# Names in blocks of 64, places summed over the experts, and a first routing written apart

### Which function is being tuned?

```python
def _moe_ref(x, w_gate, w1, w2):
    cap = N // E
    logits = x @ w_gate
    for idx in np.argsort(-logits.flatten()):
        tok, e = int(idx) // E, int(idx) % E
        if assigned[tok] >= 0 or counts[e] >= cap:
            continue
        assigned[tok] = e
        counts[e] += 1
    for e in range(E):
        mask = assigned == e
        out[mask] = np.maximum(x[mask] @ w1[e], 0.0) @ w2[e]

def _moe2_ref(x, w_in, w_out):
    h = x @ w_in
    return (h * np.clip(h + 3.0, 0.0, 6.0) / 6.0) @ w_out
```

### Which lines change?

- The one-hot `at_q` is 64 wide, not 128. A slot is split into a block (of 64) and a place within it; `names` has six blocks for three tiles of 128, and each token tile sends its names by two matmuls, one to partitions 0 to 63 and one to 64 to 127 of the result.
- Places are multiplied by the candidates and summed over experts first, and the result is then compared with the own expert's limit on 24 elements; `own_limit` is computed for each routing. The update of `not_run` is a function of its own, called later in the first routing.
- The first routing has code of its own: of 24 tiles, 16 are counted in pairs and the last eight one by one into the first half of the counts, so that `rest` can be taken before these are counted; the products for `names` are done by GpSimd.
- `w_out` is allocated ahead of the attention's buffers; its loads are where they were.

```diff
-        self.to_127, self.tile_no = sb("to_127", [128, 128], BF16), sb("tile_no", [128, TILES])
-        self.part_no, self.third_no = sb("part_no", [128, 1]), sb("third_no", [128, ET])
+        self.to_Q, self.tile_no = sb("to_Q", [128, Q], BF16), sb("tile_no", [128, TILES])
+        self.part_no, self.block_at = sb("part_no", [128, 1]), sb("block_at", [128, BLOCKS])
...
-        at_q = sb("at_q", [128, TILES, 128], BF16)
-        above = at_q[:, 0:TILES // 2, :].rearrange("p t (h j) -> p (t h) j", h=2)
+        at_q = sb("at_q", [128, TILES, Q], BF16)
+        assert J == Q
+        above = at_q
...
+            def name_first():
+                over_block = [128, TILES, BLOCKS]
+                pool.wait_ge(first_block, 1)
+                pool.tensor_tensor(names[:, :, 0, :], at_block[:, :, :], tile_no[:, :].unsqueeze(2).to_broadcast(over_block),
+                                   ALU.mult).then_inc(first_names, 1)
+                pool.tensor_scalar(names[:, :, 1, :], at_block[:, :, :], part_no[:, 0:1], None, ALU.mult).then_inc(first_names, 1)
+
+            name_first()
...
+            def limits(e):
+
+                link(dve.tensor_tensor(open_logits[:, :, :], choice[:, :, :], tile_wide(limit[:, :]), ALU.mult))
+                link(dve.tensor_reduce(own_limit[:, :], open_logits[:, :, :], AX.X, ALU.add))
...
+            def leave(e):
+
                 link(dve.scalar_tensor_tensor(not_run[:, :], not_run[:, :], pick[:, 0:1], not_run[:, :], ALU.not_equal, ALU.mult))
...
             def assign(e):
 
                 link(dve.tensor_tensor(flat(place), flat(upto), W, ALU.add))
-                link(dve.tensor_tensor(flat(got), flat(place), ect(limit[:, :]), ALU.is_lt))
-                link(dve.tensor_tensor(flat(got), flat(got), flat(cand), ALU.mult))
-                link(dve.tensor_tensor(flat(place), flat(place), flat(got), ALU.mult))
+                link(dve.tensor_tensor(flat(place), flat(place), flat(cand), ALU.mult))
                 link(dve.tensor_reduce(slot_add[:, :], place[:, :, :, :].rearrange("p e c t -> p t (e c)"), AX.X, ALU.add))
-                link(dve.tensor_tensor(slot[:, :], slot[:, :], slot_add[:, :], ALU.add))
+                link(dve.tensor_tensor(held[:, :], slot_add[:, :], own_limit[:, :], ALU.is_lt))
+                link(dve.tensor_tensor(held[:, :], held[:, :], slot_add[:, :], ALU.mult))
+                link(dve.tensor_tensor(slot[:, :], slot[:, :], held[:, :], ALU.add))
...
             def name(e):
 
-                over_t = [128, TILES, ET]
+                over_block = [128, TILES, BLOCKS]
                 link(dve.tensor_scalar(slot_i[:, :], slot[:, :], pick_base[:, 0:1], None, ALU.subtract))
-                link(dve.tensor_scalar(slot_q[:, :], slot_i[:, :], 127, None, ALU.bitwise_and))
-                link(dve.tensor_scalar(slot_t[:, :], slot_i[:, :], 7, None, ALU.logical_shift_right))
+                link(dve.tensor_scalar(slot_q[:, :], slot_i[:, :], Q - 1, None, ALU.bitwise_and))
                 link(dve.tensor_copy(q_f[:, :], slot_q[:, :]))
-                link(dve.tensor_copy(t_f[:, :], slot_t[:, :]))
-                link(dve.tensor_tensor(at_t[:, :, :], tables.third_no[:, :].unsqueeze(1).to_broadcast(over_t),
-                                       t_f[:, :].unsqueeze(2).to_broadcast(over_t), ALU.is_equal))
-                link(dve.tensor_tensor(names[:, :, 0, :], at_t[:, :, :], tile_no[:, :].unsqueeze(2).to_broadcast(over_t), ALU.mult))
-                link(dve.tensor_scalar(names[:, :, 1, :], at_t[:, :, :], part_no[:, 0:1], None, ALU.mult))
+                link(dve.scalar_tensor_tensor(block_f[:, :], slot[:, :], pick_base[:, 0:1], q_f[:, :], ALU.subtract, ALU.subtract))
+                link(dve.tensor_tensor(at_block[:, :, :], tables.block_at[:, :].unsqueeze(1).to_broadcast(over_block),
+                                       block_f[:, :].unsqueeze(2).to_broadcast(over_block), ALU.is_equal))
+                link(dve.tensor_tensor(names[:, :, 0, :], at_block[:, :, :], tile_no[:, :].unsqueeze(2).to_broadcast(over_block), ALU.mult))
+                link(dve.tensor_scalar(names[:, :, 1, :], at_block[:, :, :], part_no[:, 0:1], None, ALU.mult))
 
             def name_q(e, half):
...
-                shape = [128, TILES // 2, 128]
-                dve.tensor_tensor(at_q[:, tiles, :], to_127[:, :].unsqueeze(1).to_broadcast(shape),
+                shape = [128, TILES // 2, Q]
+                dve.tensor_tensor(at_q[:, tiles, :], to_Q[:, :].unsqueeze(1).to_broadcast(shape),
                                   q_f[:, tiles].unsqueeze(2).to_broadcast(shape), ALU.is_equal).then_inc(names_ready, 1)
...
+            def first_cuts(r):
+                dve.tensor_scalar(cuts[:, :], one_to_J[:, :], steps[:, r:r + 1], low[:, r:r + 1], ALU.mult, ALU.add).then_inc(first_cut, 1)
+                dve.wait_ge(first_cut, r + 1)
+                for tiles in (PAIRED, SINGLE):
+                    shape = [128, tiles.stop - tiles.start, J]
+                    dve.tensor_tensor(above[:, tiles, :], value[:, tiles].unsqueeze(2).to_broadcast(shape),
+                                      cuts[:, :].unsqueeze(1).to_broadcast(shape), ALU.is_ge).then_inc(above_ready, 1)
+
+            def first_full(r):
+                dve.wait_ge(pairs_counted, r + 1)
+                link(dve.tensor_tensor(rest[:, :], need[J:2 * J, :], counts[r][J:2 * J, E:2 * E], ALU.subtract))
+                dve.wait_ge(counted, r + 1)
+                link(dve.tensor_tensor(full_of[:, :], counts[r][0:J, 0:E], rest[:, :], ALU.is_ge))
+                dve.tensor_reduce(full[0:J, :], full_of[:, :], AX.X, ALU.max).then_inc(full_ready, 1)
+
+            def own_limits(e, last):
+                if not last:
+                    link(dve.tensor_tensor(open_logits[:, :, :], choice[:, :, :], tile_wide(limit[:, :]), ALU.mult))
+                else:
+                    link(dve.tensor_reduce(own_limit[:, :], open_logits[:, :, :], AX.X, ALU.add))
+
             for r in range(ROUNDS):
-                find_full(-1, r)
+                first_cuts(r)
+                first_full(r)
+                if r < 2:
+                    own_limits(-1, r == 1)
                 narrow(-1, r)
-                if r + 1 < ROUNDS:
-                    cut(-1, r + 1)
             candidates(-1)
             close(-1)
             assign(-1)
-            name(-1)
+            link(dve.tensor_scalar(slot_i[:, :], slot[:, :], pick_base[:, 0:1], None, ALU.subtract))
+            link(dve.tensor_scalar(slot_q[:, :], slot_i[:, :], Q - 1, None, ALU.bitwise_and))
+            link(dve.tensor_copy(q_f[:, :], slot_q[:, :]))
+            link(dve.scalar_tensor_tensor(block_f[:, :], slot[:, :], pick_base[:, 0:1], q_f[:, :], ALU.subtract, ALU.subtract))
+            over_block = [128, TILES, BLOCKS]
+            dve.tensor_tensor(at_block[:, :, :], tables.block_at[:, :].unsqueeze(1).to_broadcast(over_block),
+                              block_f[:, :].unsqueeze(2).to_broadcast(over_block), ALU.is_equal).then_inc(first_block, 1)
             name_q(-1, 0)
             name_q(-1, 1)
+            leave(-1)
             split(-1, 0)
             take_ids(-1)
             split(-1, 1)
             update(-1)
...
             update(-1)
             choose(0)
             cut(0, 0)
+            limits(0)
...
                     if g == LOCATE_AT:
                         close(e)
+                        leave(e)
...
                         cut(e + 1, 0)
+                        limits(e + 1)
...
-                    last = pe.matmul(ids_ps, at_q[:, t, :], names[:, t, :, :].rearrange("p c t -> p (c t)"),
-                                     start=(t == 0), stop=(t == TILES - 1))
+                    for side in range(SIDES):
+                        last = pe.matmul(ids_ps[side * Q:side * Q + Q, :], at_q[:, t, :], names[:, t, :, side * ET:side * ET + ET],
+                                         start=(t == 0), stop=(t == TILES - 1), skip_group_check=True)
...
+            def count_first(r):
+                pe.wait_ge(above_ready, 2 * r + 1)
+                for t in range(PAIRED.start, PAIRED.stop, 2):
+                    last = pe.matmul(counts[r], above[:, t:t + 2, :].rearrange("p t j -> p (t j)"),
+                                     choice[:, t:t + 2, :].rearrange("p t e -> p (t e)"),
+                                     start=(t == 0), stop=(t == PAIRED.stop - 2), skip_group_check=True)
+                last.then_inc(pairs_counted, 1)
+                for t in range(SINGLE.start, TILES):
+                    if t == SINGLE.start:
+                        pe.wait_ge(above_ready, 2 * r + 2)
+                    last = pe.matmul(counts[r][0:J, 0:E], above[:, t, :], choice[:, t, :],
+                                     start=False, stop=(t == TILES - 1), skip_group_check=True)
+                last.then_inc(counted, 1)
+
             for r in range(ROUNDS):
-                count(-1, r)
+                count_first(r)
```

(55 more changed lines are left out.)

### What did one profiled run look like?

The page is one execution under the profiler, slowest core; times in us unless marked ns, Lnnn a source line. Parts: engine busy times, 40 slices in busy tenths (PEclk is TensorE's granted clock), DMA queues, the critical chain, the costliest instruction groups (busy, mean ns, idle before and its releaser), DMA issues.

```text
span 844.7 us, 17496 instructions
## 1 busy us (share of the span) xinstructions
PE 791.2 (94%) x6242; PEld 754.6 (89%) x6242; DVE 590.7 (70%) x1125; ACT 354.2 (42%) x783; POOL 290.9 (34%) x305
## 2 busy tenths in 40 slices
PE   5999999239999999999999999999999999999996
PEld 4999987128899999999999999999999999999996
DVE  7999998787688658756866676677667766873211
ACT  4888886014434333423352334234423432343332
POOL 4344442002455313611351245035403531362133
PEclk9999999559999999999999999999999999999998
DMA  8566661024223101300230032012201210131000
GB/s 303 204 239 229 232 236 62 19 79 154 71 76 103 53 0 50 121 35 0 74 102 28 0 107 88 9 50 72 83 0 50 88 67 0 50 102 54 1 1 29
DMA packets 22407, 70.15 MB, mean 83 GB/s; under 512 B 2912, under 2 KB 9312, under 8 KB 22368
## 3 DMA queue, kind: packets, MB, share of 16 engines
q1 hardware_dynamic: 19296, 60.18, 20.5%
q0 software_dynamic: 3072, 9.44, 3.4%
HBM read 60.17 MB, written 9.44 MB: 82 GB/s over the span
## 4 chain that ended last, share of the span: by engine, by line
PE 73%; DVE 6%; issue 1%; POOL 1%; DMA 0%; ACT 0%; POOLq 0%; DVEq 0%; ACTq 0%
PE ps L1082 24%; PE ps L1086 23%; PE ps L1083 23%; PE ps L1043 1%; DVE at_q L844 1%; PE ps L1074 1%; DVE at_q L933 1%; PE ps L1065 0%; DMA rows<-x_rows,gather_ids 0%; DVE got L902 0%; POOL out L744 0%; POOL act_lo L730 0%; POOL w_out_lo L708 0%; DVE slot_add L905 0%; DVE cuts L841 0%
## 5 line engine op out<-in xcount | busy, mean ns | idle before, releaser
L730 POOL TENSOR_TENSOR act_lo<-gate,act_hi 128x384 fp32r<-128x384 f32 x128 | 152.7, 1193 | 348.4 <-ACT act_hi L799 348.1
L794 ACT ACTIVATE gate<-ps,three 128x384 f32<-128x384 f32 x128 | 74.5, 582 | 229.3 <-PE ps L1086 184.6
L1000 DVE SCALAR_TENSOR_TENSOR gate<-gate,ps 128x384 f32<-128x384 f32 x128 | 70.5, 552 | 95.8 <-ACT gate L794 93.1
L1082 PE MATMUL ps<-yT_hi,w_in_hi 128*128 128x384 f32 x384 | 133.4, 347 | 0.8 <-DVE gate L1000 0.8
L1082 PE MATMUL ps<-w_out_hi,act_hi 128*128 128x384 f32 x384 | 129.8, 338 | 0.0
L1083 PE MATMUL ps<-yT_hi,w_in_lo 128*128 128x384 f32 x384 | 129.4, 337 | 0.0
L1083 PE MATMUL ps<-w_out_lo,act_hi 128*128 128x384 f32 x384 | 128.5, 335 | 0.0
L1086 PE MATMUL ps<-yT_lo,w_in_hi 128*128 128x384 f32 x384 | 88.5, 338 | 0.0
L1086 PE MATMUL ps<-w_out_hi,act_lo 128*128 128x384 f32 x384 | 88.2, 337 | 0.1
L780 ACT ACTIVATE act_hi<-ps 128x384 fp32r<-128x384 f32 x64 | 31.5, 492 | 134.1 <-PE ps L1086 133.1
L984 DVE SCALAR_TENSOR_TENSOR act_lo<-ps,act_hi 128x384 fp32r<-128x384 f32 x64 | 35.5, 555 | 72.6 <-ACT act_hi L780 72.6
(11 more groups left out here) (182 smaller groups left out, 1547.6 us busy)
## 6 DMA issues: line engine op xcount, KB each, us to landing
raw<-in_w SPq DMA_DIRECT2D x48, 512.0 KB, 3.3
attn_wrk<-in_wrk SPq DMA_DIRECT2D x24, 770.5 KB, 4.5
attn_v<-in_v SPq DMA_DIRECT2D x24, 192.0 KB, 4.5
x_rows<-attn_x SPq DMA_DIRECT2D x24, 192.0 KB, 1.9
raw<-in_w_in SPq DMA_DIRECT2D x6, 512.0 KB, 5.3
raw<-in_w_out SPq DMA_DIRECT2D x6, 512.0 KB, 3.7
rows<-x_rows,gather_ids POOLq DMA_INDIRECT x24, 3.1
out<-rows,scatter_ids POOLq DMA_INDIRECT x24, 2.6
```

What stands on the lines that cost most here:

```text
L730: pool.tensor_tensor(act[1][:, (H1 + g) % 3, :], gate[:, g % 2, :], act[0][:, (H1 + g) % 3, :].bitcast(F32), ALU.subtract).then_inc(g_lo, 1)
L794: act_.activation(gate[:, g % 2, :], mid[g % 2], ACT.Relu, bias=three[:, 0:1]).then_inc(gate_relu, 1)
L1000: dve.scalar_tensor_tensor(gate[:, g % 2, :], gate[:, g % 2, :], 6.0, mid[g % 2], ALU.min, ALU.mult).then_inc(gate_ready, 1)
L1082: pe.matmul(out_, weights_hi, data_hi, start=start, stop=False)
```

### How fast was the old version?

| | before |
|---|---|
| time, median of 3 | 847.43 us (847.37 to 847.79) |
| profiled execution | 846.4 us, span 844.7 us |
| TensorE matmul busy | 791.2 us (94%), 6242 instructions |
| VectorE busy | 590.7 us (70%) |
| GpSimd busy | 290.9 us (34%) |
| share of the chain that ended last | TensorE 73%, VectorE 6% |
| mean granted TensorE clock | 0.973 of full speed |

### What happened to the run time?

Slower: a run takes 0.68% more time than it did.

| | before | after |
|---|---|---|
| time, median | 847.4 us (846.14 to 847.79, 4 runs) | 853.54 us (852.98 to 853.58, 4 runs) |
| profiled execution | 846.4 us, span 844.7 us | 852.98 us, span 851.3 us |
| TensorE matmul busy | 791.2 us, 6242 instructions | 800.4 us, 6454 instructions |
| VectorE busy | 590.7 us | 582.1 us |
| mean granted TensorE clock | 0.973 | 0.976 |

The ratio is 1.0068, 95% interval 1.0053 to 1.0084: 5.8 us slower by the ratio, 6.1 us by the medians. VectorE has 8.6 us less to do, and the kernel still takes longer.

What follows compares the result with a forecast made beforehand. It took TensorE to set the pace after the first routing, and the chain through VectorE within it. 847.4 - 3.0 (first routing) + 4.4 (name matmuls) = 848.8 us; it predicted 848.6, range 845.0 to 850.8.

Steps and rivals of the forecast that it cites:

- VectorE's shorter work there lies off the path: In the loop's seven experts: VectorE's reduced work was taken not to affect the time, so no gain or cost was counted.
- The doubled name matmuls: In the loop: 48 matmuls for 24 in each of seven experts, each new one 26 ns, +4.4 us in all.
- its way to the faster side: In the loop: the two 64-column halves overlap in the array, the loop pays below 1 us, kernel at 845.2 us.
- The first routing, -3.0 us: First routing: -2.5 us from its chain and -0.5 from the five rounds, so the gathers move up by 3.0 us.
- the narrower comparisons: First routing: the 128-wide comparison halves, from 3.42 to 1.7 us, -1.7 us.
- the wait ahead of the ids: First routing: waiting for GpSimd, estimated at 0.4 us and included in the chain's -2.5 us.
- GpSimd's two products: First routing: two naming operations go to GpSimd, ending some 1.8 us after the block comparison, about when the comparisons do.
- The five rounds: First routing: each hides `rest` behind the single tiles' matmuls, -0.15 us each, less 0.2 for the own limits: -0.5 us.

### Why was the prediction wrong?

The kernel became 5.8 us slower by the ratio (1.0068, interval 1.0053 to 1.0084; medians 847.4 and 853.54 us); the forecast was 848.6 us, with 845.0 to 850.8 as its range. The main cause is one that it did not count: two small VectorE operations in the loop, which compute each token's own limit, were put behind the first cut of the next routing, in the step where VectorE has the least time to spare. With these two moved one step ahead, into idle time of VectorE, and nothing else changed, the kernel took 848.51 us, and the time from the first transpose to the end fell by 3.7 us; added alone to the kernel before, they raised it from 846.16 to 851.57 us, of which 4.1 us is in the same places, the ends of the seven experts; of the rest, 1.5 us is in expert 0 in the profiled execution, where the clock fell once more. They are the largest single cost, 3.5 us, beside 2.5 us for the names and some 2 us for slightly slower products. With the two operations moved and `w_out` back at its old place, the kernel took 846.95 us beside 847.64 of the kernel before.

Point by point:

- "VectorE's shorter work there lies off the path": this is the step that failed. VectorE is 70% busy on average, but near the end of each expert there is a step (14 of its gated layer pair) with a gate, a cut, two comparisons and a split, 4.45 us from gate to gate in a loop whose step is 3.15 us. The result that TensorE needs next was ready only 0.77 us ahead of its use. With the own limits it is 5.64 us from gate to gate (0.86 for themselves, 0.33 as the split now runs beside a GpSimd operation), ScalarE's `act_hi` comes later, and TensorE stands still for 0.5 us in each of seven experts: the stretch at the end of an expert grows from 3.23 to 3.75 us, 3.55 us in all. The forecast judged the loop by the sum of VectorE's work, which fell; it priced the own limits in the first routing alone, and put them at nothing in the loop.
- The doubled name matmuls, priced at 26 ns each or +4.4 us: mis-sized. 48 hold TensorE 0.86 us where 24 held it 0.62, a pitch of 16 ns, and the stretch ahead of them is 0.11 us longer: 0.36 per expert, 2.5 us over seven. The overlap that the forecast named as its way to the faster side is there in part.
- The first routing, -3.0 us: it gave -1.5. From the choice of the expert to the ids it is -2.0 instead of -2.5: the narrower comparisons took 2.06 us and not 1.7, and the wait ahead of the ids, estimated at 0.4 us, was 0.54. That wait came about in another way than said: GpSimd's two products took 2.4 us and not 1.8, TensorE started 0.6 us after the comparisons, and its 48 matmuls took 1.45 us at a granted clock of 0.5, so that they were done 2.0 us after the comparisons and not 0.7. The five rounds were to give 0.5 and cost 0.8: eight single tiles take 0.59 us for the 0.33 of six pairs, more than hiding `rest` brings, and the own limits are not hidden in two of the rounds either. The rest of the gain, 0.3 us, lies between the ids and the transposes.
- Not forecast: expert 0 became 1.16 us shorter. Its routing had made TensorE wait for candidates and names before (a stretch of 2.52 us where 1.56 is usual), and the shorter placing and naming removed that.
- Not forecast: the allocation. With `w_out` back at its old place the kernel was 1.8 us shorter from the first transpose on, all in the products with `w_in`, which had moved with it. But those were not slower in the changed kernel than before the change (25.74 us per expert, 25.79 before, 25.52 with `w_out` back), so this is a gain that could be had and no part of the loss. The products with `w_out` are 0.02 us longer per stretch in the changed kernel, some 2 us over all experts, and this did not come back with the place of `w_out`. What makes these slower is not shown. That tile places set the time of the `w_in` products is argued from kernels in which TensorE's work there is the same; which address matters for which operand stays open, and `w_in`'s own place doesn't decide it alone, as it is the same in the kernels with 25.79 and 25.52 us.

The changed kernel gives this sum, from the first cut on: -1.5 in the first routing, -1.2 in expert 0, +3.5 for the own limits, +2.2 for the names in experts 1 to 6, and +2.3 for the slightly slower products, which is what remains and is mostly those with `w_out`: 5.3 us, of a span that is 6.6 us longer. The other 1.3 us are in the attention, whose end comes between 152.5 and 154.4 us in executions of kernels that compute it in the same way. The late end goes with a later rise of TensorE's clock near the start: sixteen matmuls at 16 us take 2.08 us in the four late executions and 1.16 in the four early ones. Both executions of the changed kernel that were profiled had it late.

### What carries over to other kernels?

An engine that is idle a third of the time can still be the one with no slack in a particular step. Before an operation is added off the critical path, look at the step where it goes: the time between the two operations of that engine which feed the bottleneck, against the bottleneck's step, and put it where the engine's row shows idle time (here one step earlier, worth 3.7 us of 847). An operation's length there is not fixed either: 0.31 or 1.05 us for the same one, the longer beside a GpSimd operation. When buffers are reallocated along with a change, undo that alone once: here it was worth 1.8 us, though the change had lost nothing by it in those products.

### What did the runs show of the hardware?

- Loading 64 stationary columns of bf16, time after time into the same half, took longer than loading 128. In the first routing, at half the granted clock, eight matmuls with 128 columns follow each other every (0.38 - 0.17) / 7 = 30 ns, and eight with 64 columns, all to the same half, every (0.59 - 0.19) / 7 = 57 ns; by the start times past the first two, every 27 and 54 ns. The Trainium skill, "TensorE: Matmul & The Clock Gate", section "Weight-path perf modes — Fast Weight Load (FWL) and DoubleRow", says that the fast load is used for 128 weights of a type other than FP32; the trace agrees, with twice the pitch for half the columns.
- When the 64-column matmuls alternate between the halves, the pitch is 16 ns at the full clock, (0.94 - 0.17) / 47, and (1.45 - 0.2) / 47 = 27 ns at the lower one, against 26 ns for 128 columns at the full clock and 27 at the lower one.
- Some VectorE operations last longer when they begin while a GpSimd operation runs. The same `cuts` operation (64 elements) took 0.31 us with none beside it and 1.05 us when it began 0.01 us after an `act_lo` of 1.02 us; a split of 1.22 us took 1.55 with 0.48 us of an `act_lo` still to run. Others did not: the gate, which reads PSUM, took 0.55 us either way.
- The same products ran at 25.4, 25.5 or 25.75 us per 16 stretches in kernels in which TensorE does the same there and the tiles lie elsewhere.
